# Allocating the raw input tile ahead of the working tiles in SBUF

## The diff under test

`x_raw` (three blocks of 262 fp32 columns, 3144 bytes in each partition) is declared behind `x1` instead of behind `abs_b`. So `x_raw` takes the address that `conv` had, and everything declared between the two places moves up by its size: `conv`, `tail_twice`, `tail_part`, `out_main`, the `gated` tiles, `denom`, `numer`, `seed`, `frac_high`, `frac_low` and the small tiles. The allocator's default alignment is 32 bytes, which rounds the 3144 bytes up to 3168. The weights, `x0` and `x1` stay where they are. No instruction, wait or shape changes.

```diff
@@ -77,6 +77,7 @@
             return {part: sb(f"{name}_{part}", [P, T], F32R) for part in ("high", "low", "tail_high", "tail_low")}
 
         x0, x1 = split_set("x0"), split_set("x1")
+        x_raw = sb("x_raw", [P, BLOCKS, block_cols])
         conv = sb("conv", [P, BLOCKS, HALF])
         tail_twice = sb("tail_twice", [P, T])
         tail_part = sb("tail_part", [P, T])
@@ -96,8 +97,6 @@
         stat = sb("stat", [P, 4])
         coef = sb("coef", [P, 6])
         abs_b = sb("abs_b", [P, 2])
-
-        x_raw = sb("x_raw", [P, BLOCKS, block_cols])
 
         up_ps = ctx.enter_context(nc.psum_tensor("up_ps", [P, UP_BANKS * T], F32))
         acc1_main, acc1_tail = bank("acc1_main"), bank("acc1_tail")
```

## The computation

```python
def _attn_ref(x, weight):                     # 7 taps, softmax over the taps of each of 8 heads
    ...
    x_pad = np.concatenate([np.zeros((B, pad, D), dtype=np.float32), x], axis=1)
    idx = np.arange(S)[:, None] + np.arange(K)[None, :]
    x_unf = x_pad[:, idx, :].reshape(B, S, K, H, group)
    out = np.einsum('hk,bskhg->bshg', w, x_unf)
    ...
def _moe_ref(x, w_gate, w_val, w_out):
    gate = 1.0 / (1.0 + np.exp(-(x @ w_gate)))
    val = x @ w_val
    return (gate * val @ w_out).astype(np.float32)

def _moe2_ref(x, w_in, w_out, a, b):
    h = x @ w_in
    h2 = h * h
    h3 = h2 * h
    P = a[0] + a[1] * h + a[2] * h2 + a[3] * h3
    Q = 1.0 + np.abs(b[0]) * np.abs(h) + np.abs(b[1]) * h2
    g = P / (Q + 1e-06)
    return (g @ w_out).astype(np.float32)
```

## The kernel as it stood

| | |
|---|---|
| time, median of three runs | 1326.0 us (1325.67 to 1326.2) |
| profiled execution: its time / its span | 1326.2 us / 1324.4 us |
| PE busy | 1268.6 us (96%), 5440 matmuls |
| DVE busy | 1252.1 us (95%) |
| ACT busy | 1104.4 us (83%) |
| POOL busy | 657.9 us (50%) |
| chain that ended last | PE 85%, DVE 9%, issue 3%, ACT 2%, POOL 1%, DMA 0% |

### Its profile

How to read it: one execution, slowest core, us unless ns; L and a number is a source line. 1 busy time by engine, 2 the same in 40 slices (tenths; PEclk the granted TensorE clock), 3 DMA queues, 4 the chain that set the end, 5 groups by cost and what they waited for, 6 DMA issues and landing times.

```text
span 1324.4 us, 16870 instructions
## 1 busy us (share of the span) xinstructions
PE 1268.6 (96%) x5440; PEld 1022.6 (77%) x5440; DVE 1252.1 (95%) x1201; ACT 1104.4 (83%) x1278; POOL 657.9 (50%) x337
## 2 busy tenths in 40 slices
PE   5989999999999999999999999999999999999867
PEld 4868887787878878787787878878787887888645
DVE  7779999999999999999999999999999999998998
ACT  6579898888988888898888888888898988889774
POOL 1425555454456456455454456456455555554433
PEclk9989999999999999999999999999999999999998
DMA  8000000000100001000000100000000000000000
GB/s 226 21 0 21 1 12 21 9 25 0 32 0 12 20 2 30 0 12 20 8 24 0 32 0 12 20 8 24 0 16 16 12 20 0 20 0 13 1 12 12
DMA packets 15960, 23.66 MB, mean 18 GB/s; under 512 B 2240, under 2 KB 10048, under 8 KB 15936
## 3 DMA queue, kind: packets, MB, share of 16 engines
q1 hardware_dynamic: 14160, 21.30, 5.7%
q10 hardware_dynamic: 1776, 2.06, 0.7%
HBM read 13.13 MB, written 6.29 MB: 15 GB/s over the span
## 4 chain that ended last, share of the span: by engine, by line
PE 85%; DVE 9%; issue 3%; ACT 2%; POOL 1%; DMA 0%; DVEq 0%; ACTq 0%; SPq 0%; POOLq 0%
PE up_ps L304 11%; PE up_ps L305 10%; PE up_ps L306 10%; PE up_ps L308 10%; PE up_ps L307 10%; PE acc_main L311 7%; PE acc_main L312 7%; PE acc_tail L313 7%; PE acc_main L314 7%; PE acc_tail L315 7%; DVE tail_twice L1110 1%; DVE denom L1190 1%; DVE numer L1153 1%; DVE denom L1180 1%; DVE numer L1161 1%
## 5 line engine op out<-in xcount | busy, mean ns | idle before, releaser
L972 POOL TENSOR_TENSOR frac_low<-denom,seed 128x1024 fp32r<-128x1024 f32 x126 | 377.0, 2992 | 542.1 <-DVE denom L1190 540.3
L963 POOL TENSOR_TENSOR gated_low<-gated,gated_high 128x512 fp32r<-128x512 f32 x192 | 263.8, 1390 | 110.1 <-ACT gated_high L658 110.1
L304 PE MATMUL up_ps<-x_high,up_high 128*128 128x512 f32 x640 | 257.9, 403 | 42.5 <-DVE x_low L1222 15.9
L305 PE MATMUL up_ps<-x_high,up_low 128*128 128x512 f32 x640 | 251.8, 393 | 0.0
L306 PE MATMUL up_ps<-x_low,up_high 128*128 128x512 f32 x640 | 251.3, 393 | 0.0
L308 PE MATMUL up_ps<-x_tail_low,up_tail 128*128 128x512 f32 x640 | 251.2, 392 | 0.0
L307 PE MATMUL up_ps<-x_tail_high,up_tail 128*128 128x512 f32 x640 | 251.1, 392 | 0.0
L304 PEld LDWEIGHTS up_ps<-x_high,up_high 128*128 128x128 f32 x640 | 121.6, 190 | 85.4 <-DVE denom L1143 26.4
L678 ACT ACTIVATE numer<-up_ps,coef 128x1024 f32<-128x1024 f32 x128 | 154.1, 1204 | 31.6 <-PE up_ps L308 29.9
L669 ACT ACTIVATE seed<-up_ps,coef 128x1024 f32<-128x1024 f32 x128 | 142.4, 1112 | 45.0 <-PE up_ps L308 27.6
L1153 DVE TENSOR_TENSOR numer<-up_ps,numer 128x1024 f32<-128x1024 f32 x128 | 156.0, 1219 | 24.0 <-ACT seed L669 18.4
(11 more groups left out here) (86 smaller groups left out, 2259.8 us busy)
## 6 DMA issues: line engine op xcount, KB each, us to landing
x_raw<-x_chunks SPq DMA_DIRECT2D x16, 393.0 KB, 3.1
out_chunks<-out_main SPq DMA_DIRECT2D x16, 256.0 KB, 2.1
tail_twice<-conv SPq DMA_DIRECT2D x60, 64.0 KB, 2.0
out_chunks<-tail_part SPq DMA_DIRECT2D x16, 128.0 KB, 2.3
numer<-w_out SPq DMA_DIRECT2D x1, 1536.0 KB, 7.8
seed<-w_out ACTq DMA_DIRECT2D x1, 1152.0 KB, 12.9
denom<-w_in SPq DMA_DIRECT2D x2, 512.0 KB, 5.0
denom<-w_gate SPq DMA_DIRECT2D x1, 576.0 KB, 5.7
```

What stands on the lines that cost most here:

```text
L304: nc.tensor.matmul(acc, up_high[:, cols], x["high"][:], start=True, stop=False)
L305: nc.tensor.matmul(acc, up_low[:, cols], x["high"][:], start=False, stop=False)
L963: nc.gpsimd.tensor_tensor(gated_low[:, b], gated[:, b], gated_high[:, b], ALU.subtract).then_inc(gated_low_done, 1)
L972: nc.gpsimd.tensor_tensor(ring(frac_low, j, 2, LOW_RING), ring(denom, j), ring(seed, j), ALU.mult).then_inc(frac_low_done, 1)
```

## Forecast, written ahead of the run

TensorE was taken to set the pace, with VectorE close behind. Terms of 0 for TensorE, 0 for VectorE and 0 to 1 us for the load, 0.3 us likely, gave 1326.3 us, range 1323.5 to 1331.0.

## Timing with the edit

The kernel now needs 0.76% more time.

The changed kernel took 1335.9 us (median; 1335.45 to 1337.26) against 1326.1 us for the kernel before (four runs of each), a ratio of 1.0076 with a 95% interval of 1.0058 to 1.0093. It is 9.8 us slower.

The account below looks back on a forecast made before the run.

Parts of the forecast that it names:

- What bounds the kernel: Steady state: TensorE sets the pace, busy 79.34 of 80 us, with VectorE close behind at 77.41 us.
- VectorE's reads do not care where they start: Convolution taps reading `x_raw` at seven starts, four bytes apart: median 1010 ns, few longer; VectorE's term 0.
- the 0.3 us set aside for them: Loads into `denom`, `numer` and `seed` in the first 33 us: 0 to 1 us, 0.3 us likely.
- The step that failed: Matmuls on `frac_high` (389 ns) and `x_high` (390): distance between moving operand and weights does not matter, 0 us.
- TensorE's term of the sum: All matmuls: the moved operands change TensorE's time by 0 us.
- The prediction's own words on the old starts: Everything behind `x0`, `x1` and weights: starts that were multiples of 1024 bytes are now 96 bytes past one.
- The rival: Down products: some 2240 matmuls read off their old boundary, 4 ns more each, 1335 us; slower by over 0.2%: 0.23.

## Afterwards

### Why the prediction was wrong

The forecast was no change, 1326.3 us in a range of 1323.5 to 1331.0, and the kernel took 1335.9 us. The main cause is shown: **before, every moving operand (the tile streamed through TensorE) started a multiple of 256 bytes from the weights; the change put those of the down products 96 bytes off that, and each of their 2240 matmuls then takes some 6.5 ns more.**

- *What bounds the kernel* was right: TensorE, busy 79.34 of 80 us in the steady state, at a granted clock of 1.00. That is why a few ns per matmul reach the time.
- *VectorE's reads do not care where they start* held for this change: its busy time is 1252.1 us before and 1252.3 after. The loads kept their pace too (227 and 225 GB/s in the first 33 us), so the 0.3 us set aside for them was not needed.
- *The step that failed* is the one that put TensorE's term of the sum at 0: matmuls reading `frac_high` lasted 389 ns and those reading `x_high` 390, "so the distance between moving operand and weights does not matter". The term measured 9.8 us. The two rows compared operands far apart, but at the same distance modulo 256 from their weights, 0, as are all matmuls of the kernel before. They could not show what the change would do, which was to make that distance 96. The prediction's own words on the old starts, multiples of 1024 bytes, were wrong as well: they are 128 bytes past one, and so are those of the weights. With 160 unused bytes behind `x_raw`, which make the distance 0 again in the new order, the time was 1325.5 us. With every tile of the kernel before moved by 32 bytes, weights too, it was 1325.8; with the weights left behind it was 1346.1; with the weights moved by 128 bytes and everything behind them by 256 it was 1342.0.
- *The rival had the place and nearly the size*: it named the 2240 matmuls of the down products, at 4 ns each, and 1335 us, which lay outside the range that was given. That this met 1335.9 is in part luck: each costs 6.5 ns, and shorter waits give a part back (below). Its reason, a start off an old boundary, was not the right one either: with every large tile from `conv` on at a multiple of 256 bytes the kernel still took 1334.7 us.

Where the 9.8 us come from: the pitch of the down products' matmuls (from one start to the next) rose from 227 to some 234 ns, which for 2240 of them is 15 us. In the stretch that holds the steady state, before and after,

```profile
core 0: us, PE busy (x) PEld busy (x) DVE busy (x) ACT busy (x) POOL busy (x), PEclk, DMA share, GB/s
110.00:1200.00 1090.00, 1081.61 (x4696) 875.43 (x4695) 1051.35 (x1004) 946.42 (x1094) 574.81 (x292) 1.00 0.05 13
```

```profile
110.00:1200.00 1090.00, 1082.21 (x4655) 869.24 (x4654) 1045.44 (x999) 938.58 (x1083) 570.68 (x289) 1.00 0.05 13
```

1090 us held 4696 matmuls before and 4655 after, 232.1 and 234.2 ns for one; 4696 times the difference (2.04 ns before rounding) is 9.6 us, so nearly the whole loss arises here. It is less than 15 us, because waits got shorter: distances of 300 ns and more between starts, mostly behind waits, add up to 114.8 us before and 95.2 after, while 48 fewer fall among them (11 us at 227 ns), so those waits themselves shrank by about 9 us. Up products cost 2 to 3 us more, with a mean pitch 1.2 ns longer behind `x_high` and 1.7 behind `x_low`, although their distance is still 0; why is open. Together, 15 and 2 to 3 less 9 are 8 to 9 us, against 9.1 us between the spans of the two profiled executions (1324.4 and 1333.5 us). A slower TensorE leaves VectorE, at 76.75 of 80 us instead of 77.41, more slack to be ready in time. That this is why the waits shrank was read from the trace and not tested.

The table puts the cases together; the last column is the time of the whole kernel.

| moving minus weights, modulo 256 | seen in | median of a matmul | us |
|---|---|---|---|
| 0, all matmuls | before; new order with 160 bytes; all moved by 32 | 389 | 1326.1; 1325.5; 1325.8 |
| 32, down products | 32 bytes ahead of `conv` | 393 to 397 | 1335.8 |
| 96, down products | the changed kernel | 394 to 399 | 1335.9 |
| 128, down products | 32 bytes behind `x_raw` | 392 to 398 | 1334.7 |
| 128 `gated`, 0 `frac` | unused bytes in three places | 387 to 398; 389 | 1331.2 |
| 32, all | 32 bytes ahead of `x0` | 395 to 396 | 1346.1 |
| 128, all | weights moved by 128, all else by 256 | 392 to 395 | 1342.0 |

Not tried: distances of 64 and other multiples of 32, so whether one of them is free is open. Why 32 costs more than 128 when all matmuls pay is open as well. That the cost comes from the two reads, of the moving operand and of the next weights, meeting in the memory is a guess that fits: the runs show only that the relative place counts, and none had matmuls without loads of weights beside them.

### What to carry to other kernels

Where TensorE is the bound and weights are loaded beside the running matmuls, as with the fp32r matmuls of 512 columns here, compute the start of each moving tile minus that of its weights, modulo 256, from the order of declaration. Keep it at 0, which costs at most some unused bytes ahead of a tile; here the choice is worth up to 20 us of 1326. Other types and shapes were not measured. An odd-sized tile (3144 bytes here) belongs behind all the others, or gets a pad. And a row that shows two things alike is evidence on a change only if they differ in what the change changes.

### What the runs showed of the hardware

- A 512-column fp32r matmul follows the one before it after 227 ns when moving operand and weights are a multiple of 256 bytes apart, and after 232 to 234 ns when they are 32, 96 or 128 bytes off that. A multiple of 512 is not needed: in the changed kernel with 160 unused bytes behind `x_raw`, `frac_high` lies 256 modulo 512 from its weights, and its matmuls last 389 ns.
- What counts is where TensorE's two operands lie relative to each other. Weights 128 bytes off, which in the steady state no other engine reads, slowed all matmuls (1342.0 us). With `conv`, `denom`, `numer` and `seed`, which the other engines use, 32 bytes past a multiple of 64, and the `frac` tiles back at distance 0, the matmuls on `frac` kept their 389 ns.
- The Trainium skill, in "SBUF — State Buffer", section "A bandwidth-pool intuition that's wrong (but worth ruling out)", gives TensorE a second, independent read port for loading weights, and its section "SBUF: two separate sides" says that TensorE never waits on anyone. As to other engines, the 389 ns of the `frac` matmuls just told agree. But the two reads of TensorE are not free of each other's place: the same instructions lose 6 ns each by where the weights lie (1325.8 against 1346.1 us), and the measurement decides.
- The same page of the Trainium skill, section "Operand start alignment", says of its rule that it is about legality, not speed. This case's trace agrees: every address used is a legal one, and they differ by 1.5% in time.
- VectorE's durations did not change with the start, in the one shift looked at: the operation that writes `frac_high` took 1337 ns before and after, with its tiles 96 bytes further modulo 1024.
